# Routing in groups of units during attention, one DRAM region per expert, w3 products shared between two gaps

## The diff under test

- Routing is done for nine groups of units (four, four, four, and then twos) while attention runs: VectorE chooses a group's experts (`choose`), TensorE counts the rank of every token within its expert (`rank_group`), VectorE makes the rows (`assign`), and GpSimd scatters the group's units.
- sorted_x becomes one region of 3072 + 128 rows per expert, so a row needs no count of the other experts. Only 128 rows past each expert's end are cleared, by SyncE; a ninth region, written by nothing, stands behind them. The rows by tile, needed for the gather, are made later, behind the scatters.
- The w3 products are shared: 0 to 3 stand before and around tile 0, 4 to 7 around the last tile's second product and the gather. Their high and low parts get three homes in `ht_r`.
- In attention the decay of the state goes from one VectorE product with a masked factor to four ScalarE copies with a scale per partition; the state is then updated in two halves of partitions. Logits are copied by group, by ScalarE.

```diff
     NT = (N - 1) // P + E
-    PADS = -(-NT // (CH - 2))
+    REG = N + P
     WCOLS = KC * F
     PIECE = WCOLS // 2
     GT = B
     GN = GT * P
 
     QD, VD = 2, 3
-    assert (B, NP, KC, FC) == (4, 4, 3, 8) and WCOLS == FC * DM and D <= HALF
-
-
-    sorted_x = nc.dram_tensor("sorted_x", [PADS * (CH - 2) * P, DM], F32, kind="Internal").ap()
-    padded = sorted_x.rearrange("(t p) n -> t p n", p=P)
+    assert (B, NP, KC, FC) == (4, 4, 3, 8) and WCOLS == FC * DM and D <= HALF and U == 24
+
+
+    sorted_x = nc.dram_tensor("sorted_x", [(E + 1) * REG, DM], F32, kind="Internal").ap()
     sorted_y = nc.dram_tensor("sorted_y", [NT * P, DM], F32, kind="Internal").ap()
     WO = 2
     FIRST = WO + 4
+    GROUPS = [(0, 4), (4, 8), (8, 12), (12, 14), (14, 16), (16, 18), (18, 20), (20, 22), (22, 24)]
+    group_of = [n for n, (a, b) in enumerate(GROUPS) for _ in range(a, b)]
+    LOGITS = 8
...
+        (w3n, xn, xt_r, hn, yn, ht_r) = region(
             wp_at,
-            ("w3n", [P, 2, F], F32), ("ht_r", [P, 2, 2, FC, P], F32R), ("xn", [P, DM], F32),
-            ("xt_r", [P, 2, KC, P], F32R), ("hn", [P, F], F32), ("yn", [P, DM], F32))
-        assert 2 * F + 2 * 2 * FC * P <= 2 * QD * NP * P + QD * (RUN + 1) + 4 * RUN + 2 * NP * P
-
-        (xd, xdt, a_sb, c_sb, o_sb) = region(
+            ("w3n", [P, 2, F], F32), ("xn", [P, DM], F32), ("xt_r", [P, 2, KC, P], F32R), ("hn", [P, F], F32),
+            ("yn", [P, DM], F32), ("ht_r", [P, 3, 2, FC, P], F32R))
...
+        w3_home = [0, 1, 2, 1, 2, 1, 2, 1]
...
+            def clear_end_of(e, landed):
+
+                row = nc.sync.value_load(free_row[0:1, e:e + 1], min_val=0, max_val=(E + 1) * REG - P)
+                sp.dma_start(sorted_x[bass.ds(row, P), :], zero_row[:]).then_inc(landed, 16)
+
+            sp.wait_ge(free_made, 1)
+            clear_end_of(0, first_pad)
+            sp.wait_ge(first_pad, 16)
+            sp.wait_ge(scattered, 16 * U)
+            sp.dma_start(xn[:, :], sorted_x[E * REG:E * REG + P, :]).then_inc(x_in, 16)
+            for e in range(1, E):
+                clear_end_of(e, other_pads)
...
+            def scatter(u):
+
+                pool.wait_ge(slots_made, group_of[u] + 1)
+                pool.wait_ge(x_kept, u + 1)
+                g.indirect_dma_start(
+                    out=sorted_x[:, :], out_offset=bass.IndirectOffsetOnAxis(ap=slot[:, u:u + 1], axis=0),
+                    in_=x_all[:, u, :], in_offset=None, bounds_check=(E + 1) * REG - 1, oob_is_err=False).then_inc(
+                        scattered, 16)
...
+            scatter_step = []
+            for u in range(U):
+                ready = GROUPS[group_of[u]][1] + 3
+                while scatter_step.count(ready) == 2 and ready < U:
+                    ready += 1
+                scatter_step.append(min(ready, U))
...
-            pool.wait_ge(slots_made, 1)
-            pool.wait_ge(x_kept, U)
-            pool.wait_ge(pad_out, 16 * (CH - 2))
-            for i in range(U):
-                g.indirect_dma_start(
-                    out=sorted_x[:, :], out_offset=bass.IndirectOffsetOnAxis(ap=slot[:, i:i + 1], axis=0),
-                    in_=x_all[:, i, :], in_offset=None, bounds_check=NT * P - 1, oob_is_err=False).then_inc(
-                        scattered, 16)
+            for u in range(U):
+                if scatter_step[u] == U:
+                    scatter(u)
 
             pool.wait_ge(scattered, 16 * U)
-            pool.wait_ge(tables, 1)
+            pool.wait_ge(routed, 1)
...
+            def rank_group(n):
+
+                a, b = GROUPS[n]
+                pe.wait_ge(counted, n + 1)
+                wait(pe, slots_made, n)
+                dst = ps_rank[:, 0:(b - a) * E]
+                t.matmul(dst, lhsT=later[:], rhs=hot[:, a:b, :].rearrange("p u e -> p (u e)"), start=True, stop=False)
+                t.matmul(dst, lhsT=ones[:], rhs=upto[:, a:b, :].rearrange("p u e -> p (u e)"), start=False,
+                         stop=True).then_inc(ranked, 1)
...
+                for n, (a, b) in enumerate(GROUPS):
+                    if i == b + 2:
+                        rank_group(n)
...
-            for i in range(FC - 1):
-                w3_product(i, i % 2)
+            w3_part(0, front)
+            rank_group(len(GROUPS) - 1)
+            pe.wait_ge(updated, 2 * U)
+            t.matmul(ps_total, lhsT=ones[:], rhs=upto[:, U, :], start=True, stop=True).then_inc(ranked, 1)
+            w3_part(0, rear).then_inc(wp_made, 1)
+            pe.wait_ge(slots_made, len(GROUPS))
+            pe.wait_ge(free_made, 1)
+            w3_product(1)
...
-            pe.wait_ge(tables, 1)
-            pe.wait_ge(w3_high, 2 * FC)
-            pe.wait_ge(w3_low, 2 * FC)
+            w3_part(2, front)
             pe.sem_inc(tile_done, 1)
             turn_x(0)
-            first_product(0, experts_of(0)[0])
-
-            w3_product(FC - 1, (FC - 1) % 2)
+            w3_part(2, rear).then_inc(wp_made, 1)
+            first_product(0, 0)
+
+            w3_product(3)
             turn_x(1)
             turn_h(0)
+            pe.wait_ge(tables, 1)
...
+            w3_product(4)
             second_product(NT - 1, this)
+            w3_product(5)
+            w3_product(6)
+            w3_part(7, front)
...
+            w3_part(7, rear).then_inc(wp_made, 1)
...
+            def carry_state(i):
+
+                act.wait_ge(behind_made, i + 1)
+                wait(act, updated, 2 * (i - B + 1))
+                wait(act, y_made, i - 2)
+                for p in range(NP):
+                    last = s.activation(carried[:, i % 3, p, :], state[:, i % B, p, :], ACT.Copy,
+                                        scale=behind[:, i % 2, p * SEG:p * SEG + 1])
+                last.then_inc(decayed, 1)
...
-            def fill_with_zeros(t):
-                act.dma_start(padded[t * PADS:(t + 1) * PADS, :, :].rearrange("t p n -> p t n"),
-                              zero_row[:].unsqueeze(1).to_broadcast([P, PADS, DM])).then_inc(pad_out, 16)
-
-            act.wait_ge(zeroed, 3)
+            def take_logits(n):
+
+                a, b = GROUPS[n]
+                act.wait_ge(logits_made, b)
+                first = DM + a % LOGITS * 2 * E
+                s.copy(logit[:, a:b, :].rearrange("p u e -> p (u e)"),
+                       bank[4][:, first:first + (b - a) * 2 * E]).then_inc(logits_in, 1)
...
+                row = nc.scalar.value_load(row_code[0:1, bass.ds(j, 1)], min_val=0, max_val=(E + 1) * REG - P)
+                act.dma_start(xn[:, :], sorted_x[bass.ds(row, P), :]).then_inc(x_in, 16)
...
-                wait(dve, decayed, i)
-                d.tensor_tensor(decay[:, :, :], total.to_broadcast([P, NP, 2]), own_half[:, :, :],
-                                ALU.mult).then_inc(decay_made, 1)
+                d.reciprocal(segments(seed[:, :])[:, :, 0:1], segments(back)[:, :, 0:1]).then_inc(inverted, 1)
...
-                dve.wait_ge(decay_made, i + 1)
-                wait(dve, updated, i - 2)
-                d.tensor_tensor(carried[:, i % 3, :, :].rearrange("p n (r e) -> p (n r) e", r=2),
-                                state[:, i % B, :, :].rearrange("p n (r e) -> p (n r) e", r=2),
-                                decay[:, :, :].rearrange("p n r -> p (n r)").unsqueeze(2).to_broadcast([P, H, D]),
-                                ALU.mult).then_inc(decayed, 1)
...
-                d.tensor_tensor(state[:, i % B, :, :].rearrange("p n e -> p (n e)"), ps_v[:, 0:NP * 2 * D],
-                                carried[:, i % 3, :, :].rearrange("p n e -> p (n e)"), ALU.add).then_inc(updated, 1)
-
-            def keep_logits(i):
-                dve.wait_ge(logits_made, i + 1)
-                d.tensor_copy(logit[:, i, :], ps_logit).then_inc(logits_in, 1)
+                for r in range(2):
+                    half, own = slice(r * HALF, (r + 1) * HALF), slice(r * D, (r + 1) * D)
+                    d.tensor_tensor(state[half, i % B, :, own],
+                                    ps_v[half, 0:NP * 2 * D].rearrange("p (n e) -> p n e", n=NP)[:, :, own],
+                                    carried[half, i % 3, :, own], ALU.add).then_inc(updated, 1)
...
+            def choose(n):
+
+                a, b = GROUPS[n]
+                w = b - a
+                lg = logit[:, a:b, 0:E]
+                rev_w = rev[:].unsqueeze(1).to_broadcast([P, w, E])
+
+                def each(ap):
+                    return ap[:, a:b].unsqueeze(2).to_broadcast([P, w, E])
+                dve.wait_ge(logits_in, n + 1)
+                turn(d.tensor_reduce(top[:, a:b], lg, AX_X, ALU.max))
+                turn(d.tensor_tensor(key[:, a:b, :], lg, each(top), ALU.is_ge))
+                turn(d.tensor_tensor(key[:, a:b, :], key[:, a:b, :], rev_w, ALU.mult))
+                turn(d.tensor_reduce(ktop[:, a:b], key[:, a:b, :], AX_X, ALU.max))
+                turn(d.tensor_tensor(hot[:, a:b, :], rev_w, each(ktop), ALU.is_equal))
+                for u in range(a, b):
```

(111 more changed lines are left out.)

231 lines of the change are left out of this document (109 added, 122 removed).

## What the kernel has to compute

```python
def _attn_ref(q, k, v, alpha):            # (4, 8, 768, 48) each
    for t in range(S):
        state = alpha[:, :, t, :, None] * state + np.einsum('bhd,bhe->bhde', k[:, :, t], v[:, :, t])
        y[:, :, t] = np.einsum('bhd,bhde->bhe', q[:, :, t], state)

def _moe_ref(x, w_gate, w_output_gate, w1, w2):   # x (3072, 384), E = 8, F = 1024
    logits = x @ w_gate
    e_idx = np.argmax(logits, axis=1)
    probs = np.exp(logits - logits.max(-1, keepdims=True))
    probs /= probs.sum(-1, keepdims=True) + 1e-09
    gate_w = probs[np.arange(N), e_idx]
    eom = 1.0 / (1.0 + np.exp(-(x @ w_output_gate)))
    for e in range(E):
        mask = e_idx == e
        out[mask] = gate_w[mask, None] * eom[mask, e, None] * (np.maximum(x[mask] @ w1[e], 0.0) @ w2[e])

def _moe2_ref(x, w1, w2, w3, w_out):
    return ((x @ w1) * (x @ w2) @ w3) @ w_out
```

## Baseline

| what | value |
|---|---|
| time, median of 3 runs | 847.09 us (845.69 to 850.36) |
| profiled execution, its own time | 847.13 us |
| its span in the profile | 845.4 us |
| TensorE (PE) busy | 801.2 us, 95% |
| PE weight loads busy | 708.4 us, 84% |
| VectorE (DVE) busy | 341.4 us, 40% |
| ScalarE (ACT) busy | 227.5 us, 27% |
| GpSimd (POOL) busy | 273.6 us, 32% |
| chain that ended last | PE 90%, POOL 3%, issue 3%, DVE 2% |

### Profiler output for the unedited kernel

How to read it: one execution, slowest core, us unless ns; L and a number is a source line. 1 busy time by engine, 2 the same in 40 slices (tenths; PEclk the granted TensorE clock), 3 DMA queues, 4 the chain that set the end, 5 groups by cost and what they waited for, 6 DMA issues and landing times.

```text
span 845.4 us, 13807 instructions
## 1 busy us (share of the span) xinstructions
PE 801.2 (95%) x4671; PEld 708.4 (84%) x4672; DVE 341.4 (40%) x550; ACT 227.5 (27%) x428; POOL 273.6 (32%) x201
## 2 busy tenths in 40 slices
PE   5999999886799999999999996799999999999998
PEld 4999999886699999999999995688888888888886
DVE  7899999572122222222222220331333313233130
ACT  2443343332122222222222221221222212223130
POOL 3366666247612534762626610210100101000000
PEclk9999999989799999999999998799999999999999
DMA  5777987656833748784947810210000101000000
GB/s 178 245 243 242 314 311 256 215 183 214 246 127 121 261 143 286 254 273 145 293 151 249 254 37 23 71 37 38 26 26 25 37 37 38 25 12 0 37 1 38
DMA packets 46513, 120.74 MB, mean 143 GB/s; under 512 B 4752, under 2 KB 19856, under 8 KB 46480
## 3 DMA queue, kind: packets, MB, share of 16 engines
q1 hardware_dynamic: 18000, 54.62, 20.1%
q0 software_dynamic: 13664, 39.33, 14.1%
q10 hardware_dynamic: 14816, 26.35, 9.2%
HBM read 68.57 MB, written 21.82 MB: 107 GB/s over the span
## 4 chain that ended last, share of the span: by engine, by line
PE 90%; POOL 3%; issue 3%; DVE 2%; DMA 1%; ACT 1%; POOLq 0%; ACTq 0%; DVEq 0%
PE bank L456 67%; PE bank L403 5%; PE bank L386 3%; PE bank L507 3%; PE bank L405 3%; PE bank L423 3%; POOL sorted_x L349 2%; PE bank L415 2%; PE bank L391 2%; PE bank L481 1%; PE bank L432 1%; PE bank L551 1%; DMA xd<-sorted_y,slot 0%; DMA sorted_x<-x_all,slot 0%; POOL xd L370 0%
## 5 line engine op out<-in xcount | busy, mean ns | idle before, releaser
L456 PE MATMUL bank<-xdt,wt 128*128 128x512 f32 x864 | 200.8, 393 | 1.5 <-DVE xdt L965 1.5
L456 PEld LDWEIGHTS bank<-xdt,wt 128*128 128x128 f32 x864 | 163.3, 190 | 36.2 <-issue 1.9
L456 PE MATMUL bank<-wt,ht_r 128*128 x744 | 139.1, 342 | 2.4 <-DVE ht_r L834 2.4
L456 PE MATMUL bank<-wt,xt_r 128*128 x558 | 136.8, 399 | 2.0 <-DVE xt_r L929 1.4
L456 PEld LDWEIGHTS bank<-wt,ht_r 128*128 128x128 f32 x744 | 130.1, 190 | 2.8 <-issue 2.6
L313 POOL TENSOR_TENSOR wt<-stage,wt 128x1536 fp32r<-128x1536 f32 x32 | 112.2, 3506 | 50.9 <-DMA wt<-stage 50.6
L456 PEld LDWEIGHTS bank<-wt,xt_r 128*128 128x128 f32 x558 | 103.5, 190 | 23.4 <-issue 2.6
L456 PE MATMUL bank<-c_r,wp 128*128 128x512 f32 x432 | 101.4, 395 | 0.0
L456 PEld LDWEIGHTS bank<-c_r,wp 128*128 128x128 f32 x432 | 81.4, 188 | 19.0
L834 DVE TENSOR_TENSOR ht_r<-bank,ht_r 128x512 fp32r<-128x512 f32 x62 | 40.0, 687 | 127.4 <-ACT ht_r L647 127.4
L370 POOL DMA_INDIRECT xd<-sorted_y,slot x24 | 24.4, 1015 | 201.1 <-PE bank L551 111.9
(11 more groups left out here) (109 smaller groups left out, 881.5 us busy)
## 6 DMA issues: line engine op xcount, KB each, us to landing
wt<-stage POOLq DMA_DIRECT2D x36, 768.0 KB, 6.1
stage<-in_stream SPq DMA_DIRECT2D x32, 768.0 KB, 5.0
qk_t<-in_qk SPq DMA_DIRECT2D x24, 512.0 KB, 5.7
al_t<-in_alpha SPq DMA_DIRECT2D x24, 258.5 KB, 3.3
sorted_x<-zero_row ACTq DMA_DIRECT2D x4, 1536.0 KB, 11.6
xn<-sorted_x ACTq DMA_DIRECT2D x31, 192.0 KB, 2.4
sorted_y<-yn ACTq DMA_DIRECT2D x31, 192.0 KB, 1.9
v_nat<-in_v SPq DMA_DIRECT2D x24, 192.0 KB, 3.0
```

The lines of the kernel that those rows point to most:

```text
L456: last = t.matmul(dst, lhsT=left(l, c), rhs=right(r, c), start=c == 0 and (l, r) == (HI, HI), stop=c == blocks - 1 and l == LO)
```

## On the chip

The kernel now needs 0.8% less time.

The kernel after takes 846.72 us (median of 20 runs, 834.8 to 850.6) where the kernel before takes 847.43 us (845.5 to 851.9). The ratio of the two is 0.992 (95% interval 0.9896 to 0.9944), but only eleven of the new kernel's 20 runs go into it: the nine that lie over 1.5% above its fastest (847.7 us and more, at mean granted clocks of 0.957 to 0.972) are left out as slow. The gain is then 0.1% by the medians of all runs and 0.8% by the ratio; 813 us was forecast.

What follows compares the result with a forecast made beforehand. The prediction took TensorE as the engine that ends last nearly everywhere, almost tied with VectorE in attention. It summed 847 - 34 (first gap) - 2 (warm clock) + 3 (attention) = 814 us and predicted 813 us, range 804 to 826.

Steps and rivals of the forecast that it cites:

- the stretch behind attention: Between the last gate product and the tile loop: 28 us instead of 62, a gain of 34 us.
- the gap before the last layer: Around the last tile's second product and the gather: four moved w3 products (16.8 us) run there nearly free.
- the warm clock: In the gap before the last layer and that layer's first group: a warm clock gives back about 2 us.
- attention pays net 3 us: In attention: routing bursts stall TensorE, some time is won between them, net +3 us.
- a burst at 0.5 to 1 us of stall: In attention, just after the state update: nine bursts each stall TensorE by some 0.5 to 1 us.
- way to slower: In attention: bursts, ScalarE decays and GpSimd scatters cost 2 us in each of 24 units, 48 us, giving 860 us; slower 0.04.
- The decay on ScalarE: In attention: VectorE loses a 0.55 us decay multiply per unit; about 3 us won between the bursts.

## Review

### Why the prediction was wrong

**Main cause.** The time hardly moved because two large terms cancel. The stretch between attention and the loop over tiles shrank from 62.2 to 33.1 us, and attention grew by 25.5 us, since it now holds routing work for which neither VectorE nor GpSimd had room. With the routing of all units put behind attention again, and everything else of the change kept, attention ended at 164.7 us instead of 192.1 us.

**Right: the stretch behind attention.** The prediction said that it falls from 62 to 28 us, by the scatters made early and by four w3 products moved out. It fell to 33.1 us. With only the scatters put back behind attention it was 46.7 us; with only the four products moved back, 55.2 us, and the kernel took 867.6 us instead of 846.7. The forecast had 25 us of work and 3 us of waits in it. TensorE is busy for 28.4 us there, at a mean clock of 0.87, and waits 4.7 us, most of it for the first tile (2.4 us) and for the second (1.9 us: its load stood behind all eight clearings and then took 8.0 us beside three weight loads).

**Right: the gap before the last layer takes four products for nothing.** The last tile with store and gather went from 31.3 to 31.7 us, though 16.8 us of products were added; TensorE is busy for 22.5 us of the 22.6 us from the first of these products to the last layer, at clock 1.00. The 2 us expected of the warm clock are in the last layer, whose first 72 matmuls take 16.53 us instead of 18.74 us. That layer is 5.1 us shorter; the other 2.9 us were not forecast.

**Wrong: attention pays net 3 us.** This is the step that failed: the term measured 25.5 us. The prediction named the burst (the seven to nine short dependent VectorE operations that choose a group's experts), the engine, and the near tie of TensorE and VectorE, 39.34 and 39.58 us busy in 40 us. It then priced a burst at 0.5 to 1 us of stall, as if VectorE had slack for the rest, and gave the scatters no price in its sum. There was no slack: without routing a unit takes 6.32 us, and VectorE's operations for it fill them. In periods of a unit, against these 6.32 us:

- A burst of four units and its later `assign` (three operations that turn ranks into rows) cost 2.1 and 0.5 us, a burst of two 1.3 to 1.5 us. A burst of four is 3.6 us long, because its adds wait for GpSimd; 1.6 us come back, because GpSimd is done when VectorE's next products run. With scatters behind attention and the bursts inside, the periods add up to 14.6 us over those without any routing, with units at the lower clock counted at their usual length.
- The scatters cost 6.1 us more, by the same count. The prediction named them only in its way to slower. Two scatters take GpSimd 2.3 us and push its masks and subtraction back, so that VectorE's product for k takes 1.18 us instead of 0.96 and its product for q 2.17 us instead of 1.58: 0.8 us in each such unit.
- Falls of TensorE's clock to 1.2 GHz behind a stall cost 6.0 us in the profiled execution: periods of 7.81, 11.75 and 8.58 us in place of 6.8, 6.8 and 8.3. With 7 surplus matmuls (they compute nothing) in each stall there was none of the three, and the kernel took 835.2 us. The prediction thought of the clock only outside attention.
- The decay on ScalarE gave back 1.4 us, 0.08 us in each of 17 units: the period without routing is 6.32 us instead of 6.40. The prediction expected 3.

14.6 + 6.1 + 6.0 - 1.4 is 25.3 us, of 25.5. The sum of the stages in the profiled execution is 847.1 + 25.5 - 29.1 + 0.5 - 5.1 = 839 us.

**Not seen: the spread.** The median lies 7.5 us above this profiled execution. Over the 20 runs the mean granted clock goes from 0.988 (834.8 us) to 0.957 (850.3 us), its correlation with the time is -0.93, and it is below the profiled execution's 0.982 in 16 of the other 19. So most executions lose more to the clock than the one that was profiled; where they lose it no trace shows. A stall of about 2 us sometimes brings the lower clock and sometimes does not, and what decides it was not measured. The 33 us between the prediction's sum (814 us) and the median are then 22.5 us of attention, 5 us of the stretch behind it and 7.5 us of spread, less 2.6 us that the last layer gave beyond the forecast.

**What made VectorE full.** In attention GpSimd subtracts 18 thirds of weight pieces (for the low parts of the weights), one per unit, and beside a subtraction VectorE's product for q takes 1.57 us instead of 0.69, and a scan behind a burst 3.60 us instead of 1.59. With nine of the thirds put behind the scatters, the units there took 6.22 us, which is TensorE's own time, and a burst of two, 1.5 us long, cost only 0.45 us; the kernel took 827.1 us. With this, four larger groups and surplus matmuls in the two remaining stalls it took 821.1 us, 3.1% less than the kernel before (0.9654 to 0.9718). That is 8 us from the forecast, but by three changes that the forecast did not have.

The strongest way to slower, as the prediction put it, was 2 us in each of 24 units, by bursts, ScalarE's decays and scatters. Half of that came (25.5 us), from the bursts, the scatters and the clock; the decays cost nothing.

### What to carry to other kernels

Before work is moved into a stage "for free", add it to the engine that is tied there, not to the one that the chain names. Where VectorE was busy 39.6 of 40 us, bursts and scatters added 21 us to 17 units. With 0.9 us taken off VectorE's work in a unit, a burst of 1.5 us cost 0.45 us. Look for what makes that engine's own operations long (here a neighbour's subtractions, 0.69 to 1.57 us) and move that first. A stall of TensorE of 2 us can be followed by a unit at half clock that costs 5 us more; filling it with surplus matmuls no longer than the stall gave 11.5 us here, and with matmuls longer than the stall 3.9 us were left of that.

### What the runs showed that was not expected

- The last layer is faster in every kernel with the new buffer layout, beyond the warm start: 304.0 us, and 306.5 us where its start was cold (sharing undone), against 309.1 and 309.2 us in the two with the old one. Its repeated stretch of 216 matmuls takes 49.0 us instead of 49.5 us, at granted clock 1.00 in both. The diff moves that layer's buffers and puts 2 KB gaps per partition between them (not shown in the diff above). That this is the reason was not tested.
- A VectorE add of 8 columns that needs 0.17 us took 1.21 us beside GpSimd's subtraction; that subtraction took 1.27 us instead of the 2.17 us that it takes beside VectorE's long products.
- In three kernels the clock also fell in the first units (periods of 10.0 to 10.5 us instead of 6.5 to 7.6); the same stretch was warm in the others.
- Correction to the description of the change: the region of expert e begins at row (8 - e) * 3200, and it is the first region, not the last, that stays empty.
